# Ending the token phase tile by tile, and half of the first expert's low part after the scatters

### Which function is being tuned?

```python
attn_out = _attn_ref(q, k, v, tau)                 # [4, 8, 576, 64]
x = attn_out.transpose(0, 2, 1, 3).reshape(2304, 512)
h = x @ w_in                                       # 512 -> 2048
x = (h - np.tanh(h)) @ w_out                       # 2048 -> 512

logits = x @ w_gate                                # 8 experts
e_idx = np.argmax(logits, axis=1)
probs = softmax(logits)
gate_w = probs[np.arange(N), e_idx]
eom = 1.0 / (1.0 + np.exp(-(x @ w_output_gate)))
for e in range(8):
    mask = e_idx == e
    ye = np.maximum(x[mask] @ w1[e], 0.0) @ w2[e]  # 512 -> 1024 -> 512
    out[mask] = gate_w[mask, None] * eom[mask, e, None] * ye
```

### What was edited?

TensorE's last block has its products, transposes and logits interleaved by tile, ScalarE copies the transposed tiles between the row copies (its last block is taken out of the loop), and GpSimd forms two of the four low pieces of w1 before the scatters and two behind them. GpSimd's load of the second half of the high part of w2 no longer waits for the first expert tile and stands right behind the scatters.

```diff
-            def split_lo(e, s, part):
+            def split_lo(e, s, part, pieces=range(PIECES)):
 
                 raw_part = (w1_raw, w2_raw)[part]
-                for n in range(PIECES):
+                for n in pieces:
...
             load_hi(0, 0, 0)
             load_hi(0, 0, 1, (0,))
-            split_lo(0, 0, 0)
+            split_lo(0, 0, 0, (0, 1))
             scatter_rows(BLOCKS - 1)
-            pool.wait_ge(xr_loaded[0], 16)
             load_hi(0, 0, 1, (1,))
+            split_lo(0, 0, 0, (2, 3))
             split_lo(0, 0, 1)
...
-            def last_downs(k):
+            def last_down(k, j):
+
+                product(FC - 2, j)
+                last = product(FC - 1, j)
+                if j < BT - 1:
+                    last.then_inc(ytile_ready, 1)
+                else:
+                    last.then_inc(y_ready, 2)
+
+            def last_downs(k, closing=False):
 
                 down_waits(k, FC - 2)
                 down_waits(k, FC - 1)
-                for j in range(BT):
-                    product(FC - 2, j)
-                    last = product(FC - 1, j)
-                    if j < BT - 1:
-                        last.then_inc(ytile_ready, 1)
-                last.then_inc(y_ready, 2)
+                last_down(k, 0)
+                last_down(k, 1)
+                if closing:
+                    transpose_y(k, 0, tails[0], True)
+                last_down(k, 2)
+                if closing:
+                    transpose_y(k, 1, tails[1], True)
+                    logits(k, 0)
+                    transpose_y(k, 2, tails[2], True)
+                    logits(k, 1)
+                    logits(k, 2)
...
-                last_downs(k)
+                if closing:
+                    pe.wait_ge(g_ready, BLOCKS * FC)
+                last_downs(k, closing)
...
-            tokens_block(BLOCKS - 1, 1, False)
-            last_block = BLOCKS - 1
-            pe.wait_ge(g_ready, BLOCKS * FC)
-            for j in range(BT):
-                transpose_y(last_block, j, tails[j], True)
-            for j in range(BT):
-                logits(last_block, j)
-            ranks(last_block)
+            tokens_block(BLOCKS - 1, 1, False, closing=True)
+            ranks(BLOCKS - 1)
...
                     act.activation(rows[:, j, 0:D], yps[j], ACT.Copy).then_inc(rows_ready, 1)
+                    if closing and j >= 1:
+                        copy_yt(k, j - 1, tails[j - 1])
+                if closing:
+                    copy_yt(k, BT - 1, tails[BT - 1])
...
-            with act.Fori(1, BLOCKS) as k:
+            with act.Fori(1, BLOCKS - 1) as k:
                 tokens_block(k, False)
-            for j in range(BT):
-                copy_yt(BLOCKS - 1, j, tails[j])
+            tokens_block(BLOCKS - 1, False, True)
             gate_exponentials(BLOCKS - 1)
```

More of the change, by code:

```diff
@@ L765, in ranks, with tokens_block @@
                 last.then_inc(ranks_done, 1)
-            def tokens_block(k, s, start):
+            def tokens_block(k, s, start, closing=False):
                 for f in range(FC):
@@ L909, in tanh, with copy_rows @@
                 act.activation(tanh_sb[f % 2][:, :], hps[f % 2], ACT.Tanh).then_inc(tanh_ready, 1)
-            def copy_rows(k):
+            def copy_rows(k, closing=False):
                 wait(act, scattered, 16 * BT * k)
@@ L934, in gate_exponentials, with tokens_block @@
                 act.activation(zexp[:, :], zsum[:, :], ACT.Exp, scale=-1.0).then_inc(zexp_ready, 1)
-            def tokens_block(k, start):
+            def tokens_block(k, start, closing=False):
                 for f in range(FC):
@@ L943, in tokens_block @@
                             gate_exponentials(k - 1)
-                copy_rows(k)
+                copy_rows(k, closing)
             tokens_block(0, True)
-            with act.Fori(1, BLOCKS) as k:
+            with act.Fori(1, BLOCKS - 1) as k:
                 tokens_block(k, False)
-            for j in range(BT):
-                copy_yt(BLOCKS - 1, j, tails[j])
+            tokens_block(BLOCKS - 1, False, True)
             gate_exponentials(BLOCKS - 1)
```

### Where does the old version spend its time?

The page is one execution under the profiler, slowest core; times in us unless marked ns, Lnnn a source line. Parts: engine busy times, 40 slices in busy tenths (PEclk is TensorE's granted clock), DMA queues, the critical chain, the costliest instruction groups (busy, mean ns, idle before and its releaser), DMA issues.

```text
span 1134.2 us, 21423 instructions
## 1 busy us (share of the span) xinstructions
PE 1022.6 (90%) x6617; PEld 890.8 (79%) x6618; DVE 592.8 (52%) x1495; ACT 334.4 (29%) x621; POOL 383.0 (34%) x282
## 2 busy tenths in 40 slices
PE   3889789879888999999999999999569999999994
PEld 2777677768777898988989989899458888888883
DVE  3999989999999654343433433334412222222321
ACT  2555555555555311112111111111112221222220
POOL 5433433352343201002020020100547757575640
PEclk9989989898999999999999999999779999999998
DMA  7644554536443425003030030000689787878620
GB/s 231 194 153 148 163 165 142 190 114 199 154 153 78 116 81 149 1 11 75 1 84 0 1 82 0 28 1 1 253 293 394 245 277 248 281 244 266 195 93 18
DMA packets 60928, 156.51 MB, mean 138 GB/s; under 512 B 10590, under 2 KB 22878, under 8 KB 56800
## 3 DMA queue, kind: packets, MB, share of 16 engines
q1 hardware_dynamic: 34688, 74.51, 20.9%
q0 software_dynamic: 23184, 76.05, 20.6%
q10 hardware_dynamic: 3024, 5.53, 1.4%
HBM read 139.78 MB, written 17.59 MB: 139 GB/s over the span
## 4 chain that ended last, share of the span: by engine, by line
PE 72%; DVE 16%; issue 7%; DMA 3%; POOL 1%; ACT 0%; SPq 0%; DVEq 0%; POOLq 0%; ACTq 0%
PE psum L702 17%; PE psum L710 16%; PE psum L844 11%; PE psum L824 11%; PE psum L608 6%; DVE prob L1016 5%; DVE rowmax_sb L1005 3%; PE psum L651 3%; PE psum L619 3%; DVE spread L1033 2%; PE psum L834 2%; DVE thr L1010 2%; PE psum L755 1%; PE psum L813 1%; DMA rows<-w_out 1%
## 5 line engine op out<-in xcount | busy, mean ns | idle before, releaser
L531 POOL TENSOR_TENSOR w_sb<-w_raw,w_sb 128x1024 f32 (+1 forms) x64 | 151.0, 2388 | 85.7 <-DMA w_sb<-w_experts 85.7
L1105 DVE TENSOR_TENSOR g<-psum,tanh 128x384 f32<-128x384 f32 x96 | 53.5, 557 | 232.2 <-ACT tanh L909 232.2
L875 ACT ACTIVATE prob<-psum,thr 128x576 f32<-128x576 f32 x144 | 106.9, 742 | 173.8 <-DVE thr L1010 173.8
L608 PE MATMUL psum<-klo,qst 128*128 128x288 f32 x320 | 113.4, 368 | 31.4 <-DVE prob L1016 16.4
L909 ACT ACTIVATE tanh<-psum 128x384 f32<-128x384 f32 x96 | 47.3, 492 | 292.0 <-PE psum L702 292.0
L702 PE MATMUL psum<-x_hi,win_hi 128*128 128x384 f32 x384 | 132.5, 345 | 0.6 <-DVE g L1105 0.6
L702 PE MATMUL psum<-x_hi,win_lo 128*128 128x384 f32 x384 | 129.2, 336 | 0.0
L702 PE MATMUL psum<-x_lo,win_hi 128*128 128x384 f32 x384 | 128.9, 336 | 0.0
L1005 DVE TENSOR_REDUCE rowmax_sb<-psum 128x1 f32<-128x576 f32 x144 | 108.9, 756 | 27.1 <-PE psum L608 26.9
L824 PE MATMUL psum<-w_sb,xt_hi 128*128 x368 | 118.8, 404 | 2.3 <-DVE xt_lo L1251 2.3
L507 POOL DMA_INDIRECT routed<-rows,slot x18 | 19.6, 1089 | 296.1 <-DVE slot L1175 292.5
(11 more groups left out here) (147 smaller groups left out, 1842.2 us busy)
## 6 DMA issues: line engine op xcount, KB each, us to landing
w_raw<-w_experts SPq DMA_DIRECT2D x64, 512.0 KB, 4.8
w_sb<-w_experts POOLq DMA_DIRECT2D x32, 1024.0 KB, 8.7
raw<-qk SPq DMA_DIRECT2D x16, 640.0 KB, 4.7
khi<-qk POOLq DMA_DIRECT2D x16, 640.0 KB, 5.3
qst<-qk POOLq DMA_DIRECT2D x16, 576.0 KB, 4.5
xr<-routed ACTq DMA_DIRECT2D x21, 257.0 KB, 5.9
raw<-qk SPq DMA_DIRECT2D x16, 288.0 KB, 3.9
x_t<-xpair SPq DMA_DIRECT2D x16, 288.0 KB, 2.2
```

Source lines behind the costliest of these rows:

```text
L531: pool.tensor_tensor(w_sb[:, columns(o + EW, CH)], raw_part[:, n * CH:n * CH + CH], w_sb[:, columns(o, CH)], ALU.subtract).then_inc(wlo_re ...
L608: last = pe.matmul(score[a][:, half, :], q_stationary(s, h, t), k[:, h, o:o + HALF], start=j == 0, stop=j == len(terms) - 1)
L875: act.activation(two(prob[g % 3][:, a * SEQ:a * SEQ + SEQ]), score[a], ACT.Exp, bias=thr[:, a, 1:2], scale=SCALE).then_inc(exp_ready, 1)
L1105: dve.tensor_tensor(g_sb[f % 2][:, :], hps[f % 2], tanh_sb[f % 2][:, :], ALU.subtract).then_inc(g_ready, 1)
```

### How fast was the old version?

| what | value |
|---|---|
| time, median of 3 runs (lowest to highest) | 1136.04 us (1134.02 to 1140.35) |
| profiled execution: span | 1134.2 us |
| TensorE busy (matmul / weight load) | 1022.6 us (90%) / 890.8 us (79%) |
| VectorE / ScalarE / GpSimd busy | 592.8 / 334.4 / 383.0 us |
| mean granted TensorE clock | 0.958 of full speed |
| TensorE busy, 800 to 820 us and 820 to 840 us | 9.56 us, 9.10 us of 20 each |
| TensorE busy, 860 to 880 us and 880 to 900 us | 20.00 us, 20.00 us |

### Did it help?

New time over old: 1.0037, so close to no change.

The change made the kernel slower by 0.4%. The median is 1142.97 us of 20 runs with the change and 1139.37 us of 20 runs without it; the ratio is 1.0037, 95% interval 1.0020 to 1.0054, which is 2 to 6 us. (Each ratio in this document is to runs of the kernel before made beside the runs it is compared with.) The forecast was 1131.5 us. Of the 11.5 us between forecast and measurement, 3.3 us belong to the kernel before: its median was 1136.04 us over the 3 runs known at the time and is 1139.37 us over 20.

The account below looks back on a forecast made before the run. Bound: the serial handover from token phase to experts, TensorE being saturated from 840 us on. Gates 3.0 plus load 1 make 4 us off 1136.04, partly a high draw, so 1131.5 us, range 1128.5 to 1134.5.

Parts of the forecast that it names:

- The interleaving gives next to nothing: Token phase's end on TensorE: products, transposes and logits already run without gap, so another order takes the same 8.4 us.
- two gate steps on VectorE: Handover: steps of 1.15 and 2.26 us waiting for GpSimd fall to about 0.2 us, slots and scatters 3.0 us earlier.
- The moved 1 MB load: Behind the scatters: leaves the last padding rows' 6.70 us, may give 2 us; loading DMA engines may take 1 back.
- The pieces moved behind the scatters cost nothing: GpSimd behind the scatters: two late pieces, no term in the sum; collisions named only as a way to end slower.
- The way named for a slower result: Handover: load and two late pieces hit scatters, pads, VectorE's first-tile copies; 5 us lost against 3, 1138 us; slower 0.06.
- The kernel before is a little faster than its median of 1136.04 us says: Whole kernel's baseline: some of the 1136.04 us looks like a high draw, the lowest run being 1134.02.
- The most likely outcome by the forecast: Whole kernel: time within 0.5% of the kernel before, chance 0.62; faster by over 0.5% had 0.32, slower 0.06.

### Why was the prediction wrong?

The main cause: GpSimd's late low pieces collided with VectorE's tile table. With the change, six pieces of 2.3 us run in one row straight behind the scatters; the table step `l_sel`, with two operands in SBUF, was held to the end of that row and took 15.14 us where it had taken 0.30. TensorE needs the table before its first expert tile. The first tile's products therefore began 35.4 us after the start of the token phase's last products instead of 29.6, and the second tile's 46.9 instead of 40.7. (Moments below, such as rows at 26.8 us, are counted from that same start.) With the six pieces made to wait for the table and nothing else altered, the step took 0.30 us again, the second tile's products began at 40.2 us, and the ratio to the kernel before went from 1.0037 (1.0020 to 1.0054) to 0.9983 (0.9961 to 1.0006).

Point by point:

- *The interleaving gives next to nothing.* Right: 8.3 us against 8.4, and alone it measured 0.9987 (0.9959 to 1.0016).
- *With two pieces ahead of the scatters, two gate steps on VectorE (`ldiff` and `lrank`) are no longer held, worth 3.0 us.* Right: they took 0.18 us each, and the step that writes the slots began 12.1 us after the start, not 15.3.
- *The moved 1 MB load gives 2 us back on the padding rows and takes perhaps 1.* Mis-sized on both sides. Moved alone, it brought TensorE's work on the first tile 2.7 us later (29.6 against 26.9 us), and the second tile's rows, which wait for the padding rows, were loaded only 0.2 us sooner. Between two versions of the change that both finish the table first, the one with the load early had the first rows at 26.8 us, the one with the load and the w2 pieces late at 23.2 us: 3.6 us, as much as the gates had gained. Nor could 2 us on the padding rows have been worth 2 us, since TensorE waited only 1.25 us for the second tile's rows before the change.
- *The pieces moved behind the scatters cost nothing.* This was the step that failed: the sum has no term for it and gives no reason. It also counted wrong: the prediction speaks of two late pieces, but taking out the wait for the first tile's rows let the four pieces of w2 follow at once, so six ran in a row. With the w2 pieces held back and two in the row, nothing was lost (ratio 0.9972, 0.9942 to 1.0002). The rows that showed two gate steps held by GpSimd's pieces were read as a reason to move pieces away from the gates, and not as a rule for the place they were moved to: the table steps stood right there, between 816 and 821 us. The way named for a slower result spoke of collisions with scatters, padding rows and VectorE's copies of the first tile, at 1138 us: a collision with VectorE, but not the one with the table.
- *The kernel before is a little faster than its median of 1136.04 us says.* Wrong: over 20 runs its median is 1139.37 us.

The most likely outcome by the forecast, a time within 0.5% of the one before, did come about, but on the slow side and through a collision that it did not have: that is luck.

Where the 6.1 us come from: the first tile's products began 5.8 us later, and they took 8.62 us instead of 7.6, more of them at the lower of TensorE's two clocks. The granted clock, from the windows view (the last three columns are clock, DMA share, GB/s), in the first tile's products before:

```profile
831.00:838.40 7.40, 7.35 (x24) 5.51 (x24) 0.00 (x0) 0.62 (x2) 5.76 (x4) 0.76 0.59 181
```

and with the change:

```profile
836.00:844.40 8.40, 8.40 (x26) 6.62 (x27) 0.00 (x0) 0.60 (x1) 2.17 (x4) 0.65 1.01 376
```

0.50 is 1.2 GHz, 1.00 is 2.4 GHz; the mean over these products fell from 0.76 to 0.65. That the longer idle time before (21.8 us instead of 12.9) did this is not shown: in a second profile of the change, after 21.8 us idle, the same products took 8.0 us at a mean of 0.71, and with the load moved alone, after 15.4 us idle, 7.35 us. Against the 5.8 and 1.0 us stands the wait of 1.25 us for the second tile's rows, which is gone; the rest, 0.6 us, was lost between the first and the second tile's products.

That this collision costs nothing while it ends before the rows land was shown by shortening it: with two pieces in the row instead of six the same step was held 5.99 us, the table was still ready before the first tile's rows, and the second tile's products began at 40.2 us.

What stays open: the handover lost 6.1 us in one profile and 5.6 in a second, while the medians of the timed runs differ by 3.6 us and the ratio's interval is 2 to 6 us; the hold itself can be seen only in profiled executions. And whether the 3.0 us that the version with the table first and the load late gains at the handover reach the end was not settled: its ratio of 0.9973 (0.9942 to 1.0003) does not exclude that nothing was gained, and its profiled execution lost 4.4 us again later, 2.24 us of them in a stop of TensorE behind a late output scatter.

### What carries over to other kernels?

When the profile shows VectorE steps stretched to the ends of GpSimd instructions, look at what VectorE does in the place to which the GpSimd work is moved, and check which of its steps read two operands from SBUF (a small copy with one was held here too, for 1.78 us). Count also what else a removed wait sets free: here it turned two pieces in a row into six. One wait on a semaphore that VectorE raises anyway keeps a long row of GpSimd work out of a short serial chain. A transfer that is hoisted out of one wait competes with whatever runs in its new place: 1 MB ahead of 257 KB that everybody waits for cost about 3 us here. And a delay off the path cost nothing here until it outlasted the wait beside it, so compare it with that wait and not with zero.

### What did the runs show of the hardware?

A small VectorE instruction was held for much longer than one GpSimd instruction: 15.14 us through six pieces (in two profiles) and 5.99 us through two, each time to within 0.2 us of the end of the row, and each time it is recorded as starting 1.14 us ahead of the first piece. Instructions that came up in the middle of a row did get in at the end of a piece: `ldiff` in 1.15 us before the change, and a 128x2 copy in 1.78 us where the pieces waited for the table. Behind the same scatter and the same load, but with no piece following at once, `l_sel` took 0.30 us. A VectorE step with one input in SBUF and one in PSUM (`xt_lo`) took 0.69 us while pieces ran, in the kernel before, and 0.69 us while none ran, with the change.

The Trainium skill, page "SBUF — State Buffer", section "Who interferes with whom", says that a VectorE instruction with two SBUF inputs contends with a GpSimd instruction that reads SBUF. The same page of the Trainium skill, section "SBUF: two separate sides", says that whichever of the two starts first gets the shared port pair for the whole instruction while the other blocks. The kind of instruction agrees with the trace: `l_sel`, `ldiff` and `lrank` all have two SBUF inputs, as have the pieces that held them. The 128x2 copy has only one, so that sentence does not cover it. The length and the order do not: the hold spanned six instructions, and the VectorE instruction is recorded as the earlier one. Why it was not let in between the pieces no run here shows. In every one of these long holds the 1 MB load stood right ahead of the pieces, and in no run does a VectorE step come up ahead of a row of pieces without that load, so whether the load has a part in the hold is open as well.
